# Token tiles turned by VectorE's 32x32 transpose after a move into lane bands, in an attention and mixture-of-experts kernel

**Profile.** How to read it: one execution, slowest core, us unless ns; L and a number is a source line. 1 busy time by engine, 2 the same in 40 slices (tenths; PEclk the granted TensorE clock), 3 DMA queues, 4 the chain that set the end, 5 groups by cost and what they waited for, 6 DMA issues and landing times.

```text
span 786.6 us, 18530 instructions
## 1 busy us (share of the span) xinstructions
PE 754.7 (96%) x6658; PEld 614.0 (78%) x6658; DVE 481.4 (61%) x1228; ACT 392.9 (50%) x844; POOL 382.7 (49%) x440
## 2 busy tenths in 40 slices
PE   4887999999999999999999999999999999999995
PEld 2435776776776765979998998998988988988984
DVE  6898898998998897976435344344344344353311
ACT  5997888888888887516233232232232242242200
POOL 0008999899899784045524414423413423423312
PEclk9998999999999999999999999999999999999998
DMA  7785443353353374229814804805715715613213
GB/s 164 215 232 157 115 135 108 105 163 107 105 166 104 92 221 149 64 38 302 270 52 81 267 5 79 267 14 77 257 20 81 246 22 101 225 36 57 42 22 46
DMA packets 51815, 98.49 MB, mean 125 GB/s; under 512 B 12832, under 2 KB 21792, under 8 KB 51744
## 3 DMA queue, kind: packets, MB, share of 16 engines
q1 hardware_dynamic: 40448, 74.55, 30.9%
q0 software_dynamic: 10720, 22.72, 15.3%
q10 hardware_dynamic: 576, 0.29, 0.2%
HBM read 66.38 MB, written 20.53 MB: 110 GB/s over the span
## 4 chain that ended last, share of the span: by engine, by line
PE 81%; DVE 4%; DMA 3%; issue 2%; ACT 1%; POOL 0%; POOLq 0%; DVEq 0%; ACTq 0%
PE ps L799 27%; PE po L816 24%; PE po L711 10%; PE ps L629 9%; PE pt L656 6%; DMA out_rows<-ys,iscat 2%; PE pt L635 2%; PE pt L670 1%; PE pt L643 1%; ACT work L1390 1%; DVE ohlo L1105 1%; DVE hT L1138 0%; DMA xg<-x_rows,rowi 0%; DMA xg<-x_rows,igath 0%; DVE wlo L1013 0%
## 5 line engine op out<-in xcount | busy, mean ns | idle before, releaser
L816 PE MATMUL po<-whi,hT 128*128 128x512 f32 (+1 forms) x640 | 161.2, 396 | 0.1
L799 PE MATMUL ps<-xT,whi 128*128 128x310 f32 (+1 forms) x960 | 159.9, 305 | 0.0
L1537 ACT ACTIVATE hT<-ps 128x310 fp32r<-128x310 f32 x112 | 48.2, 430 | 197.6 <-PE ps L799 197.6
L799 PEld LDWEIGHTS ps<-xT,whi 128*128 128x128 f32 x960 | 142.3, 189 | 0.8
L816 PEld LDWEIGHTS po<-whi,hT 128*128 128x128 f32 (+1 forms) x640 | 118.0, 188 | 25.8 <-DVE hT L1138 0.6
L1299 DVE SCALAR_TENSOR_TENSOR hT<-ps,hT 128x310 fp32r<-128x310 f32 x112 | 53.9, 481 | 133.1 <-ACT hT L1537 133.1
L1604 POOL TENSOR_SCALAR work<-work,rcp 128x576 f32<-128x576 f32 (+1 forms) x160 | 117.7, 745 | 20.5 <-DVE rcp L994 19.5
L1390 ACT ACTIVATE work<-ns,nmax 128x576 f32<-128x576 f32 (+1 forms) x160 | 123.1, 770 | 3.3 <-DVE nmax L981 3.1
L981 DVE CUSTOM_DVE_ANT_0 ns<-ps,slab 128x576 f32<-128x576 f32 (+1 forms) x160 | 119.8, 750 | 7.6 <-PE ps L629 5.9
L1646 POOL DMA_INDIRECT xg<-x_rows,igath x38 | 42.0, 1105 | 155.2 <-DVE ys L1314 73.7
L1659 POOL DMA_INDIRECT out_rows<-ys,iscat x35 | 60.2, 1720 | 96.7 <-DMA out_rows<-ys,iscat 66.6
(11 more groups left out here) (182 smaller groups left out, 1097.3 us busy)
## 6 DMA issues: line engine op xcount, KB each, us to landing
wraw<-in_mw SPq DMA_DIRECT2D x64, 512.0 KB, 10.5
slab<-work SPq DMA_DIRECT2D x33, 288.0 KB, 3.7
qraw<-in_qT SPq DMA_DIRECT2D x64, 144.0 KB, 2.8
vs<-in_v SPq DMA_DIRECT2D x32, 160.0 KB, 2.3
out_rows<-zeros SPq DMA_DIRECT2D x32, 152.0 KB
kraw<-in_kT SPq DMA_DIRECT2D x64, 72.0 KB, 2.4
x_rows<-xnat SPq DMA_DIRECT2D x8, 576.0 KB, 4.1
xg<-x_rows,igath POOLq DMA_INDIRECT x38, 3.7
```

What stands on the lines that cost most here:

```text
L799: mm = nc.tensor.matmul(ps[n % 4 // 2][:, n % 2, 0:w], w1s[i][pw][:, c, f * P:(f + 1) * P], x[px][:, c, :], start=j == 0 and c == 0, stop= ...
L816: mm = nc.tensor.matmul(po[0:m, (i + t) % 2, :], hT[px][:, at:at + m], w2s[i][pw][:, c, :], start=j == 0 and c == 0, stop=j == 2 and c == ...
```

**Timings so far.**

| what | value |
|---|---|
| time, median of 3 runs | 790.91 us |
| the profiled execution: its own time | 788.83 us |
| its span | 786.6 us |
| TensorE busy (PE) | 754.7 us, 96% of the span |
| VectorE busy (DVE) | 481.4 us, 61% |
| ScalarE busy (ACT) | 392.9 us, 50% |
| chain that ended last, share of TensorE | 81% |
| in it, the two layers of matmuls, L799 and L816 | 27% and 24% |
| ScalarE's evacuation of a first-layer group, L1537 | 430 ns each |
| VectorE's part of it, L1299 | 481 ns each |
| weight load, 512 KB each, issue to landing (median) | 10.5 us |

**Task.**

```python
# q, k, v: (4, 8, 576, 64); tokens N = 2304, model width D = 512, E = 8 experts, F = 1024; all float32
attn_out = softmax(q @ k.T / 8 + bias) @ v
x = attn_out.transpose(0, 2, 1, 3).reshape(N, D)
top2, top2_w = the two best experts of each token and their weights
for e in range(E):
    for k in range(2):
        mask = top2[:, k] == e
        h = np.maximum(x[mask] @ w1[e], 0.0)               # first layer,  512 -> 1024
        out[mask] += top2_w[mask, k, None] * (h @ w2[e])   # second layer, 1024 -> 512
```

**Change tried.** The tiles of the loop's blocks are no longer turned by TensorE, except tiles 0 to 3 of the loop's first block, which are turned before the loop. Instead, four DMA transfers on ScalarE's queue move the token tile `xg[t]` (128 partitions x 512) into `xgb`: band q of 32 partitions receives columns 128q to 128q+127 of all 128 tokens. One VectorE transpose of 32x32 squares writes `xt`, which lies in a part of the constants that is no longer needed; ScalarE copies the high part from `xt` into `xT[0]`, VectorE subtracts for the low part. The order of the model width over the partitions that results is another one, so the first-layer weights of the loop's later blocks are loaded with their rows permuted in the same way (`load_turned`). The weights of the loop's first block have the old order, so its last tile is moved in that order, in runs of 32 elements (`natural=True`). Tile 4 is turned in the block's own first layer (VectorE after group 4, ScalarE's copy before group 6), tile 0 of the next block in the first layer too (moves before groups 7 and 8, transpose after group 10), tiles 1 to 3 in the second layer.

```diff
-XLATE = {2: 3, 4: 4}
+QS = 4
+BAND = P // QS
@@ SyncE
+            def load_turned(i, e):
+                for c in range(W1C):
+                    sp.dma_start(wraw[i][:, c * WC:(c + 1) * WC],
+                                 mw1[bass.ds(e, 1), c * BAND:(c + 1) * BAND, :].rearrange("a p (q f) -> (a q) p f", q=QS))\
+                        .then_inc(w_loaded[i][c], 16)
+                load_expert(i, e, range(W1C, NC))
...
-                    load_expert(i, e)
+                    load_turned(i, e)
@@ TensorE
-                        if n in XLATE:
-                            xtr(b, XLATE[n], (i + XLATE[n]) % 2)
...
-                    if not last and t < XB:
-                        xtr(b + 1, t, (i + 1 + t) % 2)
...
+            xtr(1, 3, 0)
@@ VectorE
+            def turned(g):
+                dve.wait_ge(x_moved, 16 * QS * (g - 2 * BT + 2))
+                dve.wait_ge(xlo_done, C_XLO + g)
+                V.transpose(xt.rearrange("p (c r i) -> p i c r", c=CD, i=QS), xgb[:, :].rearrange("p (i c r) -> p i c r", i=QS, c=CD))\
+                    .then_inc(xg_taken, 1)
+
+            def tlow(g, t):
+                dve.wait_ge(xhi_done, g + 1)
+                cols = slice(t * ROWS, (t + 1) * ROWS)
+                V.tensor_tensor(xT[1][:, :, cols], xt.rearrange("p (c s) -> p c s", c=CD)[:, :, 0:ROWS],
+                                xT[0][:, :, cols].bitcast(F32), ALU.subtract).then_inc(xlo_done, 1)
...
-                    if n in XLATE:
-                        t = XLATE[n]
-                        xlow(BT * b + t, (i + t) % 2, t)
+                    if n == 4:
+                        turned(BT * b + BT - 1)
+                    if n == 5:
+                        tlow(BT * b + BT - 1, BT - 1)
+                    if n == 10 and not last:
+                        turned(ahead)
+                    if n == 11 and not last:
+                        tlow(ahead, 0)
+                if not last:
+                    turned(ahead + 1)
...
+                    if not last and t == 4:
+                        tlow(ahead + 3, 3)
...
-                    if not last and t < XB:
-                        xlow(g + BT, (i + 1 + t) % 2, t)
+                    if not last and t in (0, 2):
+                        tlow(ahead + 1 + t // 2, 1 + t // 2)
+                    if not last and t in (1, 3):
+                        turned(ahead + 2 + t // 2)
@@ ScalarE
+            def move(g, t, loads, bands=range(QS), natural=False):
+                act.wait_ge(xg_loaded[t], 16 * loads)
+                act.wait_ge(xg_taken, g)
+                for q in bands:
+                    lanes = slice(q * BAND, (q + 1) * BAND)
+                    if natural:
+                        act.dma_start(xgb[lanes, :].rearrange("p (i c r) -> p i c r", i=QS, c=CD),
+                                      xg[t][:, :].rearrange("p (c q r) -> p c q r", c=CD, q=QS)[:, :, q, :]).then_inc(x_moved, 16)
+                    else:
+                        act.dma_start(xgb[lanes, :], xg[t][:, q * P:(q + 1) * P]).then_inc(x_moved, 16)
...
-                    if n - 1 in XLATE:
-                        t = XLATE[n - 1]
-                        xcopy(BT * b + t, (i + t) % 2, t)
+                    if n == 6:
+                        tcopy(BT * b + BT - 1, BT - 1)
+                    if n in (7, 8) and not last:
+                        move(ahead, 0, b + 2, range(2 * (n - 7), 2 * (n - 6)))
+                    if n == 12 and not last:
+                        tcopy(ahead, 0)
+                    if n in (13, 14) and not last:
+                        move(ahead + 1, 1, b + 2, range(2 * (n - 13), 2 * (n - 12)))
...
-                    if not last and t < XB:
-                        xcopy(BT * (b + 1) + t, (i + 1 + t) % 2, t)
+                    if not last and t in (0, 2):
+                        tcopy(ahead + 1 + t // 2, 1 + t // 2)
+                        move(ahead + 2 + t // 2, 2 + t // 2, b + 2)
+                    if not last and t == 4:
+                        tcopy(ahead + 3, 3)
+                        move(ahead + 4, 4, b + 2)
...
+            move(2 * BT - 1, BT - 1, 2, natural=True)
```

More of the change, by code:

```diff
@@ L188, in build @@
         padc = cst[:, C_PAD:C_PAD + 1]
+        xt = cst[:, C_TRI:C_TRI + DM]
         thr = cst[:, C_THR:C_THR + NT]
@@ L305, in build @@
             xg = [tmp(f"xg{i}", [P, DM]) for i in range(XB)] + xlast
+            xgb = tmp("xgb", [P, DM])
             tmp("gap", [P, (nc.sbuf_top - 4 * WE * 4 - nc.sbuf_base) // 4])
@@ L417, in build @@
         xg_taken = sem("xg_taken")
+        x_moved = sem("x_moved")
         xhi_done = sem("xhi_done")
@@ L1290, in _ @@
             rows_of(ps[1][:, 1, :], NLB, BT, routed_all)
+            def turned(g):
[8 more added lines that the diff above has]
+                                xT[0][:, :, cols].bitcast(F32), ALU.subtract).then_inc(xlo_done, 1)
             def block_of(b, i, last):
+                ahead = BT * (b + 1)
                 e = dve.value_load(blocks[0:1, bass.ds(b, 1)], min_val=0, max_val=NE - 1)
@@ L1331, in _ @@
             scaled0(4)
+            xlow(8, 0, 3)
             pairs = dve.value_load(blocks[0:1, NBLK:NBLK + 1], min_val=NE // 2 - 1, max_val=NBLK // 2 - 1)
@@ L1527, in xcopy, with tcopy @@
                                      ACT.Copy).then_inc(xhi_done, 1)
+            def move(g, t, loads, bands=range(QS), natural=False):
[8 more added lines that the diff above has]
+                        act.dma_start(xgb[lanes, :], xg[t][:, q * P:(q + 1) * P]).then_inc(x_moved, 16)
+            def tcopy(g, t):
+                act.wait_ge(xg_taken, g + 1)
+                nc.scalar.activation(xT[0][:, :, t * ROWS:(t + 1) * ROWS],
+                                     xt.rearrange("p (c s) -> p c s", c=CD)[:, :, 0:ROWS],
+                                     ACT.Copy).then_inc(xhi_done, 1)
             def block_of(k, i, last):
                 b = 2 * k + i
+                ahead = BT * (b + 1)
                 for n in range(C_HALVES):
                     half, f = divmod(n, CF)
-                    if n - 1 in XLATE:
-                        t = XLATE[n - 1]
-                        xcopy(BT * b + t, (i + t) % 2, t)
+                    if n == 6:
[6 more added lines that the diff above has]
+                        move(ahead + 1, 1, b + 2, range(2 * (n - 13), 2 * (n - 12)))
                     act.wait_ge(h_ready, C_HALVES * b + n + 1)
@@ L1559, in _ @@
             xcopy(7, 1, 2)
+            xcopy(8, 0, 3)
+            move(2 * BT - 1, BT - 1, 2, natural=True)
             act.wait_ge(blocks_done, 1)
```

**Effect.** The kernel now needs 7.0% more time.

The changed kernel takes 845.08 us (median of 4 runs, 844.62 to 850.72) against 790.97 us before (median of 4 runs): a ratio of 1.070, 95% interval 1.064 to 1.076. The profiled execution itself took 844.62 us; its span is 842.5 us. The forecast was 781.5 us, with a range of 776.5 to 790.

What follows compares the result with a forecast made beforehand. The prediction took TensorE to bound the kernel: 790.9 us less 13.2 us for 31 tiles' transposes gives 777.7 us, and about 4 us for one first-block wait gives 781.5 us, range 776.5 to 790.

Steps and rivals of the forecast that it cites:

- What the transposes are worth: TensorE's program in the loop's layers: 31 tiles x 0.425 = 13.2 us leave the time, giving 777.7 us.
- That ScalarE and VectorE have room for the issues and the transposes: First-layer groups of 1.71 us: ScalarE and VectorE spend 0.43 and 0.48 us, so the added work per tile should fit.
- its rival: Loop blocks: late moves, or their issues holding ScalarE's evacuations, bring 803 us; slower by over 0.5% had chance 0.11.
- That the permuted loads are as fast, and so drained when tile 0 is moved: Later blocks: loads keep 4 KB runs, fill some 17 us; tile 0 is wanted at 19.7 us, no stall expected.
- The wait in the first block: Loop's first block: its last tile, moved in 2,048 pieces of 128 bytes, lands late and holds TensorE once, about 4 us.
- The way to the other side: Seven loop blocks: TensorE waits about 3 us each, beside 5 us at the first; 803 us, slower chance 0.11.
- The sums: Forecast totals as written: 777.7 + 4 = 781.5 us, and for the slower case 777.7 + 26 = 803 us.

Runs made afterwards that it cites:

- the kernel without waits: Kernel with four DMAs per chunk and tile 0 moved later, plus natural move issued earlier and the next weight load held until it landed: 776.55 us, ratio 0.983.

**Why the prediction was wrong.**

The main cause of the measured outcome is the permuted weight load, together with token moves that are issued beside it and that the first layer waits for. The prediction took the permuted load for equal to the old one because it keeps runs of 4 KB. But one such DMA has a source whose outermost dimension is 4, and the DMA engines ran at a quarter of their width: with the engines standing still and chunks outstanding, the DMA share was 0.26 at 103 GB/s, against 1.02 at 407 GB/s with the old loads. A block's load had landed 39.6 us after the block began in place of 18.7 us, and the last part of the token move issued 12 to 14 us into the block landed after 14.8 us. With the same bytes loaded by four DMAs of 32 rows each the kernel took 788.5 us in place of 845.1; with the old load put back 786.0 us. The permuted load alone, in the kernel before with TensorE still turning the tiles, cost nothing (789.6 us). The Trainium skill, in DMA: Bandwidth & Descriptors, section "Why a DMA increments its semaphore by 16 and not by 1", says that a DMA issued from SyncE or ScalarE uses the largest number of engines, up to 16, that divides the outermost dimension (above 1) of both sides; for 4 and 128 that is 4. The share of 0.26 agrees.

- **What the transposes are worth.** The prediction took 31 tiles x 0.425 = 13.2 us off TensorE and so 777.7 us without stalls. Right: a loop block without stalls fell from 57.3 to 55.2 us. With the chunks loaded by four DMAs each, tile 0 moved later, and the first block's last tile moved ahead of the weight load, the kernel took 776.55 us, 13.2 us or 1.7% below the kernel before in the same series (789.77 us).
- **That ScalarE and VectorE have room for the issues and the transposes.** Right in the later blocks: a DMA issue of ScalarE took 0.62 us in the median, a transpose 1.09 us, and with the old load and the moves at their places blocks ran at 55.2 us. Not right in the first: there one issue of the last tile's move held ScalarE for 7.05 us beside the weight load, the evacuations stood, and TensorE was idle for 5.4 us. The prediction had such a hold only in its rival.
- **That the permuted loads are as fast, and so drained when tile 0 is moved.** This is the step that failed. The argument that the permuted weight loads keep runs of 4 KB counted the size of a piece and not the number of engines that carry it. From it followed that the later blocks would not stall; five of them did, and lost 5 x (64.15 - 55.22) = 44.6 us. With the same moves at the same places and the old load they took 55.22 us.
- **The wait in the first block.** The mechanism was right, the size was not: 4 us were put down for the late landing of this block's last tile, which is moved in 2,048 pieces of 128 bytes. With the slow load that block took 79.9 us against 55.2, a loss of 24.7 us; with loads spread over all engines and tile 0 moved later it still lost 13.2 us, the move landing 19.3 us after issue. The row it was taken from, gathers landing in 6.8 to 8.5 us, had pieces of 2 KB. Held apart from the load, the same move landed within 7.8 us of its last issue.
- **The clock.** The prediction had no term for it. After each wait the granted clock was at 0.50 (1.2 GHz), and 24 matmuls took 4.95 to 6.31 us in place of 3.43 us. TensorE's busy time is 757.7 us, against 743.8 us in the kernel without waits, for the same matmuls: 13.9 us beside the 52.0 us of idle time ahead of the first layer. Together they are 65.9 us, and less the 13.2 us saved 52.7 us, close to the 54.1 us measured.
- **The way to the other side.** It was named, moves landing late behind the weight loads in every block, but priced at 3 us per block and 803 us in all. The measured price was 8.9 us in each of five blocks and 24.7 us in the first (13.2 us of it also with the loads spread), because the load itself had become slower.
- **The sums.** 777.7 + 4 is 781.7 and not 781.5, and 777.7 + 26 is 803.7 and not 803; nothing hangs on either.

Not settled: why the kernel with four DMAs per chunk, and nothing else changed, varies from 780.3 to 793 us, and so how much of its loss in the first block is due to the small pieces. Its profiled execution was its fastest, and the moves there land close to when they are wanted, so small shifts could decide; that was argued from one trace and not tried.

**What to carry to other kernels.**

When a load is given another order, count the engines that carry it and not only the bytes of a piece: look at the outermost dimension of both sides, and in the first profile look for a stretch where the DMA share stands at a fraction (0.26 here) while loads are outstanding. A transfer that an engine on the critical path will want belongs in a stretch where no bulk load is in flight, or ahead of it with the load held back; a median landing time of 2.4 us hid the five moves of 14 to 15 us and the one of 31 us that set the time. And a wait of TensorE costs more than its length, since the matmuls behind it ran at the lower clock.

**What the runs showed of the hardware.**

- With loads from DRAM whose outermost source dimension is 4, the DMA engines fell to about 103 GB/s at a share of 0.26 with chunks outstanding; with the same bytes in DMAs of 32 rows outermost the share stood at 1.0 and up to 386 GB/s until the load was nearly done.
- A 64 KB move within SBUF in pieces of 512 bytes landed after 2.2 us on free DMA engines and after 7 to 11 us beside a load spread over all engines; in 128-byte pieces after up to 19.3 us beside such a load and 31.1 us beside the permuted one.
- Issuing can block as well: an issue of ScalarE, 0.62 us in the median, took 7.05 us beside the permuted load and 8.06 us beside the old one, both times a move in 128-byte pieces; SyncE's issues of 512 KB, with a median of 0.37 us in a block before, took up to 8.1 us with the permuted loads, and 9.1 us with these loads and no move in the program.
- VectorE's transpose of 32x32 squares took 1.09 us for 128 x 512 float32; blocks in which it was never waited for ran at 55.22 us, TensorE's own time.
- Behind waits of 5 to 14 us the granted clock of TensorE was at 0.50.
